# Attention and two gated layers on one core: the mix moved behind the next scores, a second buffer for two v tiles, and 19 transposes of the identity at the start

## The diff under test

Four things are changed.

1. `mix` of a double that runs beside the chunks writes into bank 4 (`GATE_BANK`) instead of bank 6. It is issued in the same step as before, but behind the next double's `score` and ahead of `down`, and it waits until the gate of that step has been read out (`gate_ready`). `fill` no longer waits for `mixed_lo`; the next step's `up` side 0 does, since it writes bank 4. On ACT `mix_hi` goes from the step's head to behind `open_gate` and `copy_k`; on DVE `mix_lo` goes from the head to between the two halves of `mask_and_max`. The mix at a chunk's end stays where it is in the order.
2. v of doubles 2 and 3 goes to a second pair of buffers, `v_second`, laid over `staged`, with semaphores of its own, and is loaded without waiting for a mix.
3. On SP the loads v2 and v3 stand ahead of q4 and k4.
4. PE does 19 transposes of the identity into bank 3, whose result nobody reads, before `fill` of double 0.

```diff
+        v_second = place("v_second", A_STAGED, [P, V_BUFS, UB, 4 * HD])
...
+        v_second_in = [sem(f"v_second_in{i}") for i in range(V_BUFS)]
...
-                self.v_buf, self.v_loads = n % V_BUFS, n // V_BUFS + 1
+                if n < V_BUFS or not early:
+                    self.v, self.v_in = v_nat[:, n % V_BUFS, :, :], v_in[n % V_BUFS]
+                    self.v_loads = n // V_BUFS + (n < V_BUFS)
+                else:
+                    self.v, self.v_in, self.v_loads = v_second[:, n % V_BUFS, :, :], v_second_in[n % V_BUFS], 1
...
-                self.mix_bank = n % 2 if early else ATT_BANK
+                self.mix_bank = n % 2 if early else GATE_BANK
...
-            if i >= V_BUFS:
-                eng.wait_ge(mixed, i - V_BUFS + 1)
+            d = Double(i, early=i < FIRST_DOUBLES)
+            if i >= FIRST_DOUBLES:
+
+                eng.wait_ge(mixed, i - V_BUFS + 1 if i >= FIRST_DOUBLES + V_BUFS else i - FIRST_DOUBLES + 1)
...
             load_v(sp, 1)
-            load_qk(sp, 4)
             load_v(sp, 2)
             load_v(sp, 3)
+            load_qk(sp, 4)
             load_qk(sp, 5)
...
                     pe.wait_ge(turned_out, 2 * d.n)
-                    if d.n > FIRST_DOUBLES:
-                        pe.wait_ge(mixed_lo, d.n)
...
-            def mix(d):
-
-                pe.wait_ge(v_in[d.v_buf], V_IN * d.v_loads)
+            def mix(d, gates=0):
+
+                pe.wait_ge(d.v_in, V_IN * d.v_loads)
                 pe.wait_ge(turned_out, 2 * d.n + 2)
-                if d.early:
+                if not d.early:
+                    pe.wait_ge(gate_ready, gates)
+                else:
...
-            def up(s, f, side, x_off, w):
-
+            def up(s, f, side, x_off, w, mixes=None):
+
+                if mixes:
+                    pe.wait_ge(mixed_lo, mixes)
                 up_tiles(s, f, side, x_off, w, range(2, KT) if s == 0 else range(KT))
...
-                    if to_mix:
-                        mix(to_mix)
-                        to_mix = None
...
-                    up(s, f, 0, x_off, w)
+                    up(s, f, 0, x_off, w, mixes)
+                    mixes = None
...
                     if d and (f > 0 or s == 0):
                         score(d)
+                    if to_mix:
+                        mix(to_mix, s + 1)
+                        mixes = to_mix.n + 1
+                        to_mix = None
...
+            for i in range(19):
+                pe.transpose(bank(3, 0, P), ident[:, :], ident[:, :])
             fill(first[0])
...
                     open_gate(s, w)
+                    if d and (f > 0 or s == 0):
+                        copy_k(d)
+                    if to_mix:
+                        mix_hi(to_mix)
+                        to_mix = None
...
                         mask_and_max(d, 0)
+                    if mix_now:
+                        mix_lo(mix_now)
+                    if d:
                         mask_and_max(d, 1)
```

More of the change, by code:

```diff
@@ L433, in load_v @@
         def load_v(eng, i):
-            b, start, heads, buf = i // 2 // COLS, i // 2 % COLS * UQ, slice(i % 2 * 4, i % 2 * 4 + 4), i % V_BUFS
-            if i >= V_BUFS:
-                eng.wait_ge(mixed, i - V_BUFS + 1)
+            b, start, heads = i // 2 // COLS, i // 2 % COLS * UQ, slice(i % 2 * 4, i % 2 * 4 + 4)
+            d = Double(i, early=i < FIRST_DOUBLES)
+            if i >= FIRST_DOUBLES:
+                eng.wait_ge(mixed, i - V_BUFS + 1 if i >= FIRST_DOUBLES + V_BUFS else i - FIRST_DOUBLES + 1)
             for j in range(UB):
@@ L440, in load_v @@
                 skip = max(0, -a)
-                eng.dma_start(v_nat[skip:P, buf, j, :].rearrange("p (h d) -> p h d", d=HD),
-                              v[b, heads, a + skip:a + P, :].rearrange("h p d -> p h d")).then_inc(v_in[buf], 16)
+                eng.dma_start(d.v[skip:P, j, :].rearrange("p (h d) -> p h d", d=HD),
+                              v[b, heads, a + skip:a + P, :].rearrange("h p d -> p h d")).then_inc(d.v_in, 16)
         @block.sync
@@ L611, in mix @@
                             mm = pe.matmul(ps[r * HD:(r + 1) * HD, d.mix_bank, p * UQ + i * QB:p * UQ + (i + 1) * QB],
-                                           v_nat[:, d.v_buf, i, head],
+                                           d.v[:, i, head],
                                            probs_t[:, r, i * P + p * QB:i * P + (p + 1) * QB],
@@ L657, in chunk @@
                 w = width_of(c)
-                to_turn = to_mix = None
+                to_turn = to_mix = mixes = None
                 for f in range(STEPS):
@@ L910, in chunk @@
                     d = double_of(c, f)
-                    if to_mix:
-                        mix_hi(to_mix)
-                        to_mix = None
                     if d and f == 0 and s > 0:
@@ L919, in chunk @@
                     open_gate(s, w)
+                    if d and (f > 0 or s == 0):
[3 more added lines that the diff above has]
+                        to_mix = None
                     if d:
-                        if f > 0 or s == 0:
-                            copy_k(d)
                         exps(d, 0)
@@ L1199, in chunk @@
                     d = double_of(c, f)
-                    if to_mix:
-                        mix_lo(to_mix)
-                        to_mix = None
+                    mix_now = to_mix
+                    to_mix = None
                     if d and f == 0 and s > 0:
```

## The program it belongs to

```python
# q, k, v: (4 batches, 8 heads, 576 positions, 64 dims), float32
scores = (q @ k^T) / sqrt(64)          # only 0 <= row - column < 64 is kept, the rest is masked
attn   = exp(scores - rowmax); attn = attn / (sum(attn) + 1e-9)
x      = (attn @ v) as (2304 tokens, 512)
x2     = (sigmoid(x @ w_gate) * (x @ w_val)) @ w_out       # 512 -> 1536 -> 512
out    = ((x2 @ w_a) * (x2 @ w_b)) @ w_out2                # 512 -> 1536 -> 512
```

## Baseline

| | us |
|---|---|
| median of 3 runs (960.37 to 962.47) | 961.86 |
| the profiled execution | 961.99 |
| its span, first to last instruction | 960.1 |
| PE busy | 941.3 (98%) |
| PE weight loads busy | 866.1 (90%) |
| DVE busy | 634.0 (66%) |
| ACT busy | 478.3 (50%) |
| POOL busy | 188.8 (20%) |

### One profiled run, no edit

How to read it: one execution, slowest core, us unless ns; L and a number is a source line. 1 busy time by engine, 2 the same in 40 slices (tenths; PEclk the granted TensorE clock), 3 DMA queues, 4 the chain that set the end, 5 groups by cost and what they waited for, 6 DMA issues and landing times.

```text
span 960.1 us, 16406 instructions
## 1 busy us (share of the span) xinstructions
PE 941.3 (98%) x5988; PEld 866.1 (90%) x5988; DVE 634.0 (66%) x1299; ACT 478.3 (50%) x943; POOL 188.8 (20%) x277
## 2 busy tenths in 40 slices
PE   6899999999999999999999999999999999999998
PEld 4799988888888888888899999999999999999998
DVE  6678687567756667755657556758666768564756
ACT  5677685556656566624334334435254424334333
POOL 4144233143233323333433000000010000000000
PEclk9999999999999999999999999999999999999999
DMA  9859968758848856855684297667787677776672
GB/s 201 220 186 269 283 214 279 215 185 249 254 140 255 246 144 181 285 170 198 256 307 135 108 339 276 225 247 267 256 317 268 245 242 256 269 278 248 237 253 102
DMA packets 150543, 223.38 MB, mean 233 GB/s; under 512 B 84928, under 2 KB 104384, under 8 KB 148160
## 3 DMA queue, kind: packets, MB, share of 16 engines
q1 hardware_dynamic: 133504, 171.60, 54.7%
q0 software_dynamic: 15360, 50.34, 16.0%
q10 hardware_dynamic: 1600, 0.39, 0.2%
HBM read 179.83 MB, written 42.47 MB: 232 GB/s over the span
## 4 chain that ended last, share of the span: by engine, by line
PE 91%; DMA 2%; SPq 1%; DVE 1%; ACT 0%; issue 0%; DVEq 0%; ACTq 0%
PE ps L619 15%; PE ps L621 15%; PE ps L620 15%; PE ps L742 13%; PE ps L744 13%; PE ps L743 13%; PE ps L611 2%; PE ps L578 2%; DMA out<-ost 1%; PE ps L589 1%; PE ps L564 1%; DMA v_nat<-in_v 1%; PE ps L561 1%; SPq L461 0%; PE ps L755 0%
## 5 line engine op out<-in xcount | busy, mean ns | idle before, releaser
L619 PE MATMUL ps<-x_hi,gv_hi 128*128 128x512 f32 (+1 forms) x480 | 181.3, 378 | 0.0
L621 PE MATMUL ps<-x_hi,gv_lo 128*128 128x512 f32 (+1 forms) x480 | 177.3, 369 | 0.0
L620 PE MATMUL ps<-x_lo,gv_hi 128*128 128x512 f32 (+1 forms) x480 | 177.0, 369 | 0.0
L742 PE MATMUL ps<-xc,wc 128*128 128x384 f32 x504 | 171.3, 340 | 0.0
L744 PE MATMUL ps<-xc,wc 128*128 128x384 f32 x504 | 170.3, 338 | 0.0
L743 PE MATMUL ps<-xc,wc 128*128 128x384 f32 x504 | 170.2, 338 | 0.0
L1248 DVE TENSOR_TENSOR tt<-ps,tt 128x384 f32<-128x384 f32 x108 | 59.4, 556 | 85.7 <-PE ps L744 85.4
L230 POOL DMA_DIRECT2D w_raw<-in_moe_w_gate x60 | 45.7, 762 | 338.9 <-DVE wo_lo L1144 327.1
L619 PEld LDWEIGHTS ps<-x_hi,gv_hi 128*128 128x128 f32 x480 | 90.6, 189 | 12.3 <-issue 0.7
L621 PEld LDWEIGHTS ps<-x_hi,gv_lo 128*128 128x128 f32 x480 | 90.5, 189 | 11.6
L620 PEld LDWEIGHTS ps<-x_lo,gv_hi 128*128 128x128 f32 x480 | 90.7, 189 | 10.4
(11 more groups left out here) (108 smaller groups left out, 1656.0 us busy)
## 6 DMA issues: line engine op xcount, KB each, us to landing
wc<-wprep SPq DMA_DIRECT2D x54, 1024.0 KB, 6.9
wc<-wprep SPq DMA_DIRECT2D x54, 768.0 KB, 5.7
wprep<-p_out SPq DMA_DIRECT2D x18, 1792.0 KB, 7.2
w_raw<-in_moe_w_gate POOLq DMA_DIRECT2D x60, 256.0 KB, 3.7
w_raw<-in_moe_w_val POOLq DMA_DIRECT2D x60, 256.0 KB, 3.8
w_raw<-in_moe_w_out POOLq DMA_DIRECT2D x60, 256.0 KB, 4.1
v_nat<-in_v SPq DMA_DIRECT2D x64, 128.0 KB, 4.7
k_nat<-in_k SPq DMA_DIRECT2D x38, 128.0 KB, 4.6
```

The source lines that it names most:

```text
L619: pe.matmul(dst, w_h, m_h, start=first, stop=False)
L620: pe.matmul(dst, w_h, m_l, start=False, stop=False)
L621: return pe.matmul(dst, w_l, m_h, start=False, stop=last)
L742: pe.matmul(dst, w_h, m_h, start=k in (0, 1, 3) and t == 0, stop=False, skip_group_check=True)
```

## On the chip

Change in run time: -0.52%.

| | median us (range, executions) | ratio to before, 95% interval |
|---|---|---|
| before, beside the first timing | 961.69 (960.37 to 962.47, 6) | |
| changed | 957.38 (954.72 to 958.20, 6) | 0.9948 [0.9932, 0.9963] |
| changed, timed again | 954.40 (953.97 to 956.18, 6) | 0.9929 [0.9910, 0.9947] |

The change makes the kernel faster; 956.1 us was forecast, and the pooled median of its 12 executions is 954.85 us. They fall in two groups by the mean granted clock of PE over the span: seven at 0.998 or 0.999 took 953.97 to 954.85 us, five at 0.992 to 0.996 took 956.18 to 958.20 us. The forecast number lies in the gap between the two groups. The profiled execution (954.85 us, 7.14 us under the profiled one of before) is of the first group.

The account below looks back on a forecast made before the run. PE, busy 98% of the span, was taken as the bound. Terms 0.9 + 1.3 + 1.4 + 2.0 + 0.24 - 0.1 = 5.75 us gave a forecast median of 956.1 us, range 954.0 to 959.6 us.

Parts of the forecast that it names:

- The transposes: Opening: 19 transposes bring full clock for first fill and score, 0.9 us gained; bounds -0.1 to 1.4 us.
- rival 1: Opening: clock not raised for the first score and falls again at 31 us; 958.5 us; 32% in whole or part.
- v: Last early mix: its 2.12 us wait for v goes, first `up` 1.3 us earlier; bounds 0.8 to 2.1 us.
- The half clock: Behind the v wait, near 31 us: clock does not fall, 1.4 us saved, about 60% likely; bounds 0 and 1.4 us.
- The mix behind the scores: Mixes beside the chunks: 16 land behind a score, each saving 0.125 us net of joints, 2.0 us; bounds 0 to 3.0.
- scores followed by transposes: Opening row used to estimate the new joint between scores and mix: 0.82 us against a listed 0.89, no joint.
- three transposes before a mix: Opening row used to estimate the new joint: 0.42 us where three transposes take 0.32 us, a joint of 0.10 us.
- The new waits: Steps beside the chunks: delays from the moved mix and later table load mostly hidden, 0.1 us charged in all.
- 2 (the joints don't pay): Scores and mix: the new joint takes back all savings; 3.75 us gained in all, 958.1 us; chance 10%.
- 3 (nothing beyond v, half of the joints): Opening gives nothing beyond v, as ACT and DVE swallow the early score; joints save half; about 959.7 us; 9%.
- 4 (slower by the table): Table load behind the mix: `exps` and `normalise` reach turns 0.48 us late at 16 doubles; about 964 us; chance 4%.
- a move of more than 0.5 us: Untouched second half of the program: a change in its length above 0.5 us would show the prediction wrong.

Follow-up runs that it names:

- e4: The changed kernel without the 19 transposes at the start; 955.91 us, ratio 0.9943.
- e7: The changed kernel with a one-element exponential ahead of `mix_hi`, so the table load stands ahead of the wait for the mix; 954.15 us, ratio 0.9928.
- e1: The kernel before with the 19 transposes alone; 961.53 us, ratio 0.9988.
- e2: The kernel before with only v of doubles 2 and 3 in a second buffer and loaded earlier; 959.00 us, ratio 0.9970.
- e3: The kernel before with only the mix moved behind the next scores and into bank 4; 958.92 us, ratio 0.9973.
- e12: The changed kernel with the early table load and unused filler transposes in PE's gaps up to 15 us; 954.34 us, ratio 0.9924.
- e10: The changed kernel with the early table load, same kernel as e7, timed again on another chip; 953.62 us, ratio 0.9920.

## Looking back

### Why the prediction was right, point by point

**The total.** 5.75 us were forecast and 4.3 and 7.1 us measured in two timings. The mechanisms were the right ones; the profiled execution gave 1.4 us more than the sum. That 956.1 us came so near is in part luck: the two timings' medians lie 1.3 us above and 1.7 us below it, one with the clock low in four of six executions, the other in one of six, and the terms' errors partly cancel (the mix 1.4 us too small, the new waits 0.7 us too small).

**The transposes: 0.9 us forecast,** 1.3 us found in the profile. The clock rose as hoped, before the first score, and the third score and `gv_lo` both came 1.32 us earlier (26.76 instead of 28.08), near the upper bound of 1.4: all of it moved forward, as worked out. Against e4 only 0.6 us are left, because e4 escapes the collision of DVE with POOL's cast. What was forecast as a chance of not rising was in fact a chance of falling again: rival 1's condition, "it falls again", came true in five of 12 executions by their mean clock. e7's profile, with this opening, shows the fall at 14 us, not at 31 us, and a mean clock of 0.996. The four executions at 0.992 to 0.994 lost one and a half to two times as much clock, like e1's profiled one, which fell at 14 us and again at 27 us; none of the four was profiled, so whether they also fell near 31 us is open. In the median of e1 the part is worth nothing that can be told from zero.

**v: 1.3 us forecast,** 1.1 us found on top of the transposes (2.45 less 1.32), 1.8 to 2.4 us found alone (e4, e2). What was late next was `gv_lo` as worked out (0.4 us wait for it in the changed kernel). The prediction says that the waits for probabilities are PE's largest but for the start; the one for v is, with 2.4 us in two waits.

**The half clock: 1.4 us forecast at 60%.** From first `up` to the first score beside the chunks: 6.6 us before (30.88 to 37.49), 5.15 us after (28.43 to 33.58), 1.45 us. In all 12 executions of e2 the clock stayed up, so the part of the change that does it is the earlier v.

**The mix behind the scores: 2.0 us forecast, 3.4 us found.** This is the mis-sized term. Scores and mix with both joints take 2.32 us here (206.55 to 208.87) less two matmuls of 0.23; the new joint is 0, not 0.065 us, and the two joints that are left cost 0.09 and 0.11 us. Score to score in 512-wide chunks is 19.71 us now (187.16 to 206.87) and was 19.92 us (193.17 to 213.09), 0.21 us less. 16 x 0.21 is 3.4 us, and the stretch says the same: its 4.4 us less 1.45 us of clock and 0.24 us of v, plus the 0.75 us lost at the chunk end, is 3.5 us. The row "scores followed by transposes" was the nearer one. Why this joint is free was not tested. It is not that both sides are float32: in the kernel before, the float32 transposes of a turn stand between fp32r matmuls, and there is no joint on either side. From 202.06 to 203.17 it is 1.11 us, and two large matmuls of 0.23 us and six transposes of 0.107 us (three take 0.32 us, as in the prediction) are 1.10 us.

```profile
202.06 0.39 PE L621 MATMUL ps<-x_hi,gv_lo 128*128 128x512 f32 x1
202.29 0.82 PE L589 MATMUL ps<-ident,probs_a 128*128 128x128 f32 x6
202.86 0.48 PE L619 MATMUL ps<-h_hi,wo_hi 128*128 128x512 f32 x1
203.17 0.40 PE L620 MATMUL ps<-h_lo,wo_hi 128*128 128x512 f32 x1
```

What scores and mix share, and the others don't, is weights 64 columns wide (the second number of `64*64` and `128*64`). The joints stand where such a group meets one with 128, also at the prediction's row of three transposes before a mix (0.10 us); scores before transposes would have one too, and show 0.05 us at most (17.02 to 17.24 is 0.22 us, where two such transposes take 0.17 us from 17.46 to 17.63). The rows thus fit the width better than the format, and no run varies it. The Trainium skill's rule on pulled-ahead weight loads (TensorE: Matmul & The Clock Gate, Part 2), by which nothing was to be saved, fits this new joint and not the old ones.

**The new waits: 0.1 us forecast, 0.8 us found.** The delays were right: ACT's exponentials start 2.8 us after the scores' end (207.68), 1.9 us later than before,

```profile
208.65 0.48 ACT L875 CAST x_hi<-ps 128x384 fp32r<-128x384 f32 x1 [3.84 <-PE ps L619]
209.15 1.28 ACT L847 ACT_TABLE_LOAD   x1
210.44 0.40 ACT L847 ACTIVATE probs_a<-probs_a,neg_max 128x128 f32<-128x128 f32 x1
```

and no turn waits for it (here 2.3 us remain between the probabilities, at 214.50, and the turn):

```profile
213.54 0.96 DVE L1124 TENSOR_TENSOR probs_a<-probs_a,row_inv 128x768 f32<-128x768 f32 x1
...
216.83 0.82 PE L595 MATMUL ps<-ident,probs_a 128*128 128x128 f32 x6
```

`up` never waits for `x_lo`. But the place was wrong. The prediction named the turned copy as queued behind the table, and looked at the turn; the mix at the chunk's end, unmoved in the order and one `down` behind its turn, had the thinner cover. It was on none of the lists because it "stays where it is".

**The other rivals.** 2 (the joints don't pay) fell with e3. 3 (nothing beyond v, half of the joints) fell with the 1.32 us by which `gv_lo` came earlier and with e3. 4 (slower by the table) came true at one mix, the first chunk's last, instead of at 16 doubles.

### What to carry to other kernels

Work without use can raise and hold TensorE's clock (22 of 22 executions with fillers stayed at 0.999 or more), but it gained no time where it was timed beside the same kernel without fillers (e12 against e10), and a clock raised early can be taken back in a thin stretch; shortening the stretch's longest wait (v, here) was the reliable part. Put small matmuls next to each other: two joints of 0.1 us vanish each time, and whether the width of their weights is what counts remains to be tested. After moving a step, look for thin cover also at the places where the order did not change, above all at the ends of loops.

### What was not expected of the hardware

A 128x3 operation of DVE takes 1.00 us instead of 0.16 us when a 128x1024 cast of POOL has started just before it (20.38 and 20.52 us; apart, in e4, 0.16 us): it ends with the cast, at 21.5 us. The Trainium skill (SBUF — State Buffer, SBUF: two separate sides) says that VectorE and GpSimd share a port pair as an exclusive lock, held for the whole instruction while the other blocks fully, where VectorE's operation is in a 2-port mode or has two inputs in SBUF; these rows agree with the blocking, and none shows in which mode the operation ran, which has one input. It cost the chain of the opening 0.84 us in the kernel before and in the changed one. And the untouched second layer differs by up to 2.3 us between profiles (410.5 to 412.8 us), with one or two waits for `hc_hi`; a move of more than 0.5 us was a sign of being wrong in the prediction, and the changed kernel's own profile, with 0.2 us, doesn't show it.

The clock rose on transposes alone: in the changed kernel PE had done nothing but the 19 by 5.85 us, and the fill behind them runs at nearly full pace (first to third group, 5.89 to 6.38, 0.49 us; 0.78 us in the earlier trace rows). In e1's profile it rose a little later, behind the first fill transposes (5.63 to 6.41, still 0.78 us; the score at 7.89 takes 0.89 us). The Trainium skill (TensorE: Matmul & The Clock Gate, Part 4: PE-mode transpose) says that the full clock doesn't engage for transposes in transpose mode; here the measurement says otherwise, if these are in that mode, which no row shows.
